# Later weight loads in the queue's order, later splits of w_out, and tile 0's output moved to round 2, in a fused attention and SoLU kernel

### What does this kernel compute?

```python
def _attn_ref(q, k, v, cap):                # q, k, v: 4 x 12 x 448 x 64, fp32
    scores = np.matmul(q, k.transpose(0, 1, 3, 2)) / np.sqrt(64)
    scores = cap * np.tanh(scores / cap)
    attn = np.exp(scores - np.max(scores, axis=-1, keepdims=True))
    attn = attn / (np.sum(attn, axis=-1, keepdims=True) + 1e-09)
    return np.matmul(attn, v)

def _moe_ref(x, w_in, w_out, g_ln):         # x: 1792 x 768, w_in: 768 x 1024, w_out: 1024 x 768
    h = x @ w_in
    e = np.exp(h - np.max(h, axis=-1, keepdims=True))
    solu = h * (e / (np.sum(e, axis=-1, keepdims=True) + 1e-09))
    mu = np.mean(solu, axis=-1, keepdims=True)
    var = np.mean((solu - mu) ** 2, axis=-1, keepdims=True)
    ln = (solu - mu) / np.sqrt(var + 1e-06) * g_ln
    return ln @ w_out

# reference: x is the attention's output, heads side by side, 1792 tokens of 768
```

### Which lines change?

Loads of w_in stand one slot later in the queue's order and loads of w_out two. The w_out splits go from slots 21, 25, 28, 29, 31, 33, 35, 36 to 21, 25, 27, 31, 32, 35, 36, 38. In round 1 the chunks of tile 1's h are placed differently and only chunks 0 to 3 of tile 0's first output half remain; the other four stand in slots 40 and 41, and the second half in slots 42 and 43, before tile 1's transposes in slot 44. The first copy of the output waits for seven splits instead of eight (the seventh is the last from `out_rows`).

```diff
@@ -40,24 +40,26 @@
 TAIL = len(ROUND) - 1
 IN_TILE_0 = {11: [(0, 0)], 12: [(0, 1)], 15: [(1, 0)], 16: [(1, 1)], 19: [(2, 0)], 20: [(2, 1)], 23: [(3, 0)], 24: [(3, 1)],
              26: [(4, 0)], 27: [(4, 1)], 28: [(5, 0), (5, 1)]}
-IN_0 = {1: {(0, 0): (0, 1), (2, 0): (2, 3), (3, 0): (4, 5)},
-        2: {(2, 1): (0,), (3, 0): (1, 2, 3), (4, 0): (4, 5)},
+IN_0 = {1: {(0, 0): (0,), (2, 0): (1, 2), (3, 0): (3,), (4, 0): (4, 5)},
+        2: {(2, 0): (0,), (4, 0): (1, 2, 3), (5, 0): (4, 5)},
         6: {(0, 0): (0, 1), (0, 1): (2, 3), (1, 0): (4, 5)},
         7: {(0, 0): (0, 1), (0, 1): (2, 3), (1, 0): (4, 5)}}
 TURN = {1: (3, 1), 2: (4, 1), 6: (1, 1), 7: (1, 1)}
-IN_1 = {1: {(4, 0): (0, 1), (6, 0): (2, 3), (7, 0): (4, 5)},
-        2: {(5, 0): (0, 1), (6, 0): (2, 3, 4), (7, 0): (5,)},
+IN_1 = {1: {(6, 0): (0, 1), (7, 0): (2, 3), (8, 0): (4, 5)},
+        2: {(6, 0): (0, 1, 2), (7, 0): (3, 4, 5)},
         6: {(1, 1): (0,), (2, 0): (1, 2), (2, 1): (3, 4), (3, 0): (5,)},
         7: {(2, 0): (0, 1), (2, 1): (2, 3), (3, 0): (4, 5)}}
-OUT_0 = {1: {(8, 0): (0, 1, 2), (10, 0): (3, 4, 5), (11, 0): (6, 7)},
-         2: {(7, 1): (0, 1), (8, 0): (2, 3, 4, 5), (9, 0): (6, 7)},
+OUT_0 = {1: {(10, 0): (0, 1), (11, 0): (2, 3)},
+         2: {(8, 0): (0, 1, 2, 3), (9, 0): (4, 5), (10, 0): (6, 7)},
          6: {(3, 0): (0,), (3, 1): (1, 2, 3), (4, 0): (4, 5), (4, 1): (6, 7)},
          7: {(3, 1): (0, 1), (4, 0): (2, 3, 4), (4, 1): (5, 6, 7)}}
 OUT_1 = {1: {},
-         2: {(10, 0): (0, 1, 2, 3), (11, 0): (4, 5, 6, 7)},
+         2: {(10, 1): (0, 1), (11, 0): (2, 3, 4, 5, 6, 7)},
          6: {(5, 0): (0, 1, 2, 3), (5, 1): (4, 5, 6, 7)},
          7: {(5, 0): (0, 1), (5, 1): (2, 3), (6, 0): (4, 5), (6, 1): (6, 7)}}
-OUT_TILE_0 = {(0, 0): (0, 1, 2, 3), (1, 0): (4, 5), (2, 0): (6, 7)}
+
+REST_0 = {(0, 0): (4, 5, 6), (1, 0): (7,)}
+REST_1 = {(2, 1): (0, 1, 2), (3, 0): (3, 4, 5, 6, 7)}
 
 
 def form(t):
@@ -69,11 +71,11 @@
 
 H_SLOT = [max(IN_TILE_0)] + [ROUND[t] + max(IN_1[form(t)])[0] for t in range(1, TAIL)]
 TURN_SLOT = [ROUND[t] + TURN[form(t)][0] for t in range(1, TAIL)]
-OUT_0_SLOT = [ROUND[t] + max(OUT_0[form(t)])[0] for t in range(1, TAIL)]
-OUT_1_SLOT = [ROUND[2] + max(OUT_TILE_0)[0]] + [ROUND[t + 1] - 1 for t in range(2, TAIL)]
+OUT_0_SLOT = [ROUND[2] + max(REST_0)[0]] + [ROUND[t] + max(OUT_0[form(t)])[0] for t in range(2, TAIL)]
+OUT_1_SLOT = [ROUND[2] + max(REST_1)[0]] + [ROUND[t + 1] - 1 for t in range(2, TAIL)]
 
 WIN_SLOT = [3, 7, 11, 15, 19, 23]
-WOUT_SLOT = [21, 25, 28, 29, 31, 33, 35, 36]
+WOUT_SLOT = [21, 25, 27, 31, 32, 35, 36, 38]
 FIRST_BATCH = NQ * PLAIN + NQ
 
 
@@ -321,13 +323,13 @@
                         load_qk(m, 0)
                     if slot == split_slot(m - 1) + 3:
                         load_qk(m, 1)
-                if slot in WIN_SLOT[:-1]:
-                    load_win(WIN_SLOT.index(slot) + 1)
+                if slot - 1 in WIN_SLOT[:-1]:
+                    load_win(WIN_SLOT.index(slot - 1) + 1)
                 if slot == 12:
                     load_wout(0)
                     load_wout(1)
-                if slot in WOUT_SLOT[:-2]:
-                    load_wout(WOUT_SLOT.index(slot) + 2)
+                if slot - 2 in WOUT_SLOT[:-2]:
+                    load_wout(WOUT_SLOT.index(slot - 2) + 2)
             store(TAIL - 2, 1)
             for t in range(TAIL - 1, TILES):
                 store(t, 0)
@@ -487,7 +489,7 @@
                 if t > 0:
                     act.wait_ge(out_stored[n], 16 * t)
                 if t == 0:
-                    act.wait_ge(wout_split, FC)
+                    act.wait_ge(wout_split, FC - 1)
                 act.copy(out_sb[n], out_bank(t, n)).then_inc(out_copied, 1)
 
             act.dma_start(cap_sb[:, 0:1], cap).then_inc(cap_in, 16)
@@ -825,8 +827,10 @@
                 t, s = round_of(slot)
                 if t is None:
                     return
-                if t == 2 and (s, half) in OUT_TILE_0:
-                    mlp_out(0, 1, OUT_TILE_0[s, half])
+                if t == 2 and (s, half) in REST_0:
+                    mlp_out(0, 0, REST_0[s, half])
+                if t == 2 and (s, half) in REST_1:
+                    mlp_out(0, 1, REST_1[s, half])
                 if (s, half) in IN_0[form(t)]:
                     mlp_in(t, 0, IN_0[form(t)][s, half])
                 if (s, half) == TURN[form(t)]:
```

### Where does the old version spend its time?

One profiled execution on the slowest core, in us unless ns is written; L12 is line 12 of the kernel. 1 busy time (PEld: TensorE's weight loads), 2 busy tenths in 40 slices (PEclk: granted clock), 3 DMA queues, 4 the chain that ended last, 5 costly groups with the idle time before them and its releaser, 6 DMA issues.

```text
span 439.2 us, 5988 instructions
## 1 busy us (share of the span) xinstructions
PE 420.7 (96%) x2116; PEld 314.6 (72%) x2116; DVE 289.3 (66%) x479; ACT 254.5 (58%) x291; POOL 184.2 (42%) x210
## 2 busy tenths in 40 slices
PE   4799999859999999999999999999999999999997
PEld 1233366547677769778687777876877878889997
DVE  6788899999666947656676666676676650654440
ACT  5999897745686657466464646667556612122221
POOL 2087746858763373561735608356080003220000
PEclk9999999988999999999999999999999999999999
DMA  7846531364332331231322313223210000001011
GB/s 218 210 139 215 152 112 57 104 176 137 107 116 67 105 100 43 82 102 50 96 59 82 102 40 93 75 81 103 63 40 19 18 19 36 1 0 38 18 37 54
DMA packets 25902, 36.97 MB, mean 84 GB/s; under 512 B 4368, under 2 KB 24080, under 8 KB 25872
## 3 DMA queue, kind: packets, MB, share of 16 engines
q1 hardware_dynamic: 25728, 36.59, 28.1%
q10 hardware_dynamic: 144, 0.00, 0.0%
HBM read 31.07 MB, written 5.51 MB: 83 GB/s over the span
## 4 chain that ended last, share of the span: by engine, by line
PE 83%; DVE 11%; issue 2%; ACT 2%; DMA 1%; SPq 0%; DVEq 0%; ACTq 0%
PE pv_ps L742 14%; PE out_ps L818 8%; PE h_ps L782 7%; PE out_ps L820 7%; PE out_ps L819 7%; PE h_ps L784 7%; PE h_ps L783 7%; PE s_ps L730 5%; PE s_ps L731 5%; DVE tile_sum L554 4%; PE s_ps L727 4%; PE s_ps L794 3%; DVE wout_lo L607 2%; ACT p L451 1%; PE pv_ps L820 1%
## 5 line engine op out<-in xcount | busy, mean ns | idle before, releaser
L451 ACT ACTIVATE p<-s_ps,cap_sb 112x896 f32<-112x896 f32 x96 | 96.3, 1003 | 76.8 <-PE s_ps L731 69.0
L554 DVE TRANSPOSE_TENSOR_REDUCE tile_sum<-p 128x28 f32<-128x896 f32 x96 | 105.9, 1105 | 34.1 <-ACT p L457 33.6
L457 ACT ACTIVATE p<-p,cap_sb 112x896 f32<-112x896 f32 x96 | 109.1, 1137 | 3.0
L742 PE MATMUL pv_ps<-p,v 112*64 112x448 f32 x384 | 77.5, 545 | 0.0
L818 PE MATMUL out_ps<-wout_hi,lnt_lo 128*128 128x384 f32 x168 | 58.8, 350 | 0.4 <-ACT out_rows L491 0.4
L730 PE MATMUL s_ps<-q_mix,k_lo 128*112 128x448 f32 x144 | 54.1, 376 | 5.1 <-POOL q_mix L363 4.8
L820 PE MATMUL out_ps<-wout_hi,lnt_hi 128*128 128x384 f32 x168 | 57.3, 341 | 0.0
L819 PE MATMUL out_ps<-wout_lo,lnt_hi 128*128 128x384 f32 x168 | 57.3, 341 | 0.0
L742 PEld LDWEIGHTS pv_ps<-p,v 112*64 112x64 f32 x384 | 25.4, 136 | 42.8 <-issue 42.5
L782 PE MATMUL h_ps<-win_hi,x_lo 128*128 128x512 f32 x132 | 54.8, 415 | 0.5 <-POOL x_lo L396 0.5
L731 PE MATMUL s_ps<-q_mix,k_hi 128*112 128x448 f32 x144 | 53.2, 369 | 0.0
(11 more groups left out here) (114 smaller groups left out, 660.3 us busy)
## 6 DMA issues: line engine op xcount, KB each, us to landing
q_raw<-qT SPq DMA_DIRECT2D x72, 112.0 KB, 2.6
k_raw<-kT SPq DMA_DIRECT2D x72, 112.0 KB, 2.6
v<-vP SPq DMA_DIRECT2D x48, 112.0 KB, 2.2
out<-out_rows SPq DMA_DIRECT2D x28, 192.0 KB, 1.9
solu<-w_in SPq DMA_DIRECT2D x6, 512.0 KB, 3.7
out_rows<-w_out SPq DMA_DIRECT2D x4, 384.0 KB, 3.2
wout_odd<-w_out SPq DMA_DIRECT2D x4, 384.0 KB, 3.3
x_ring<-qT SPq DMA_DIRECT2D x6, 224.0 KB, 3.2
```

The lines of the kernel that those rows point to most:

```text
L451: act.activation(p[group % PROBS][0:QT, :, :], score_bank(group)[0:QT, :, 0:S], ACT.Tanh, scale=cap_sb[0:QT, 3:4]).then_inc(tanh_done, 1)
L457: act.activation(rows, rows, ACT.Exp, bias=cap_sb[0:QT, 4:5], scale=cap_sb[0:QT, 1:2]).then_inc(exp_done, 1)
L554: dve.tensor_reduce(tile_sum[:, g, :], p[group % PROBS][:, :, :].rearrange("p e (b j) -> p (e b) j", j=32), AX.X, ALU.add, apply_transpose ...
L742: last = pe.matmul(pv_ps[e * D:(e + 1) * D, 0:S], v[n % 2][:, e, g, :], probs[0:QT, e, :], start=(g == 0), stop=(g == NQ - 1))
```

### How long did it take before?

| | us |
|---|---|
| median of 3 runs | 440.21 |
| profiled execution, its own time | 440.98 |
| profiled span | 439.2 |
| TensorE busy | 420.7 (96%) |
| VectorE busy | 289.3 (66%) |
| ScalarE busy | 254.5 (58%) |
| GpSimd busy | 184.2 (42%) |

### What was predicted before the run?

TensorE's idle time before about 112 us was taken to bound the kernel. Regaining 3.8 us and part of the slow-clock matmuls, less some given back to VectorE, made 4 us less: 436.2 us, between 432.5 and 439.6.

### Did it help?

New time over old: 1.0164, so slower.

The changed kernel takes 446.38 us (median of 4 runs, 445.73 to 450.21; a fifth took 447.36) against 440.21 us for the kernel before beside it. The ratio of the runs is 1.0164 (95% interval 1.011 to 1.0217): about 7 us slower, where 4 us less had been forecast. The profiled execution is the longest of the runs, 450.21 us with a span of 448.4 us; 2.2 us of that arise before 25 us, where TensorE's clock fell for a while. With only the w_out loads moved, 1.7 us arose there too, although up to that time nothing in that program differs from the kernel before; so it is not put down to the change.

What follows compares the result with a forecast made beforehand.

Steps and rivals of the forecast that it cites:

- The wait at pair 9: Mid-kernel, pair 9's scores wait 4.8 us for GpSimd's split of q, its reload queued behind a w_out load; about 3.3 regained.
- The step that failed: At pair 9's split, GpSimd's 3.50 us idle for k goes almost whole, and with it about 3.3 us of TensorE's wait.
- the way to the other side: VectorE, busy 19.35 of 20 us, paces the slots; the wait only moves, deferred matmuls add 2.7 us: 442.9 us; slower 0.07.
- its smaller term: Around tile 0's normalisation, one VectorE split of about 1.3 us leaves, worth perhaps 0.5 of the transposes' 1.5 us wait.
- The moved output: Five output chunks to round 2, 15 matmuls, 2.7 us, paid only if TensorE idles where they stood.
- Slow matmuls: Slow-clock matmuls after the long wait, clock 0.90 in 80 to 100 us, regained in part; no separate size given.

### Why was the prediction wrong?

- **The cause of the loss.** The forecast was 4 us less, 436.2 us; the changed kernel took 446.38 us against 440.21 us. It is longer by 1.6% because three things that run in a fixed order now come at a time at which something else has to wait for them: a w_in load, an inverse root on GpSimd, and a copy on ScalarE. With the w_in loads put back and tile 1's inverse root moved behind pair 10's split, the ratio to the kernel before fell from 1.0164 to 1.0056; with tile 1's output halves also no longer meeting in slot 50, it was 1.0002 (0.9981 to 1.0023). No loss is left that the runs could show.
- **The w_in loads are the largest part that a run shows by itself.** The prediction does not mention them: it put their move at nothing, without a reason. The load of the last chunk came to stand behind q and k loads that wait for GpSimd's split and was issued at 61.53 us instead of 52.44 us (2.2 us of that are a late start of the later trace). VectorE then idled 4.49 us and TensorE 4.99 us. Added alone to the kernel before, this line costs 0.95% (0.63 to 1.26), 4.2 us; taken out of the changed kernel that already had the root moved, it brings the ratio from 1.0119 to 1.0056. Taken out alone it moved the time by no more than the runs scatter (1.0129, interval 1.0074 to 1.0184).
- **The wait at pair 9 went, and came back at pair 10.** The prediction read the 4.8 us wait of pair 9's scores for GpSimd's split of q as a reload stuck behind a w_out load. That reading was right: with those loads later the wait shrank or went. But GpSimd, no longer held up by loads, now came to tile 1's inverse root 2.3 us after VectorE began that tile's maximum, where it had been 7.0 us, waited 4.26 us there for VectorE's statistics, and pair 10's split behind it held TensorE for 3.98 us. With only the root moved behind that split the wait went and the kernel took 444.11 us, ratio 1.0119; its interval overlaps that of the changed kernel, so the share of the root by itself is read from the trace.
- **The gain itself did not exist.** The step that failed is the one that turned GpSimd's 3.50 us of idle time into 3.3 us of the kernel's. With only the w_out loads moved, TensorE's wait for the split of q did fall, from 4.79 to 1.61 us, and a wait of 3.18 us appeared for ScalarE, which itself had waited 4.45 us for VectorE's maximum over tile 1's h; in the kernel before it had waited 4.06 us for the same maximum, unseen behind the other wait. TensorE's waits from 80 to 115 us summed to 7.02 us with the loads moved and to 7.02 us without. That kernel took 442.01 us, ratio 1.0048 (1.0028 to 1.0069): no gain, and a small loss that stays open. VectorE was busy for 29.15 and 29.14 of the same 30 us, so the traces say that it paced that stretch; no run made its work there shorter to prove it. The prediction named this as the way to the other side, with 7% for slower, and should have made it the likely case. Of its smaller term, 0.5 us of the 1.5 us that tile 0's transposes wait, 0.4 us came, in the kernel freed of its three waits.
- **The moved output was not what cost; a copy beside it was.** The prediction counted five chunks of output as moved to round 2, 15 matmuls and 2.7 us, to be paid only if VectorE paced the slots. The diff moves four, 12 matmuls, 2.2 us at the same spacing, and with them still moved and the three waits gone the ratio was 1.0002, so the runs show no such price. What was measured is a price that the prediction did not have: the change also ends tile 1's first output half a slot later, the second half, begun in that slot, waited 1.35 us for the copy, and TensorE waits for nothing more after that, so that it was paid in full. Ending the first half a slot earlier took the ratio from 1.0056 to 1.0002, 2.4 us; in runs at a granted clock of 1.0 it is about the 1.35 us, and the rest goes with the clock of the other runs and is not explained.
- **Slow matmuls.** The prediction hoped to regain some of the time that matmuls at the low clock cost behind the long wait. In the changed kernel's profile two long waits are followed by 5.1 and 5.9 us at the low clock, each worth about half of itself, where the kernel before has 5.3 us behind its one.

### What carries over to other kernels?

Where an engine is 97% busy through a stretch, as VectorE was here, it may set the length of the stretch; a wait on another engine can then be slack that moves when one removes what it waits for. So look for a second wait that ends at the same moment, and add up all the waits of the stretch before counting one as a gain. When a load or a small operation is put later in an engine's program, look at what then stands ahead of it and what that waits for, not only at what it frees. Where an accumulation reuses a bank, leave time between the end of one half and the start of the next for the copy; here one slot was enough.

### What was not expected of the hardware?

What a wait costs depends on whether TensorE's clock falls around it, and that differs between traces. After the 4.99 us wait of the changed kernel matmuls of 128x512 started 0.42 us apart until about 79 us, the level of 1.2 GHz, against 0.23 us at 2.4 GHz; after a wait of 3.61 us at the same place, with only the inverse root moved, they started 0.23 us apart at once. Over whole runs the changed kernel freed of its three waits took 438.15 to 439.06 us in its five runs at a granted clock of 1.0, 438.82 to 440.11 us in five at 0.996 and 442.18 us in one at 0.992. The Trainium skill, page "TensorE: Matmul & The Clock Gate", section "What's actually happening", says that a gate lets TensorE run at either level according to how busy it has recently been; the rows here agree with that as far as the two levels go, 0.42 against 0.23 us.

VectorE's split of a w_out chunk took 0.97 or 0.98 us in five of eight places in the changed kernel but 1.90 us at 119.89 us, where GpSimd was splitting q and k beside it. At 95.99 us it was the other way round: GpSimd's subtraction for k took 1.91 us, elsewhere mostly 1.13 to 1.18 us, beside a split of VectorE that took 0.97 us. The traces show the two side by side, not the reason.
